# Weight preparation moved between stages and engines in a fused attention and two-layer MoE kernel

## The diff under test

Pieces of layer 2 are begun in the first pair: down sums 4 to 11 of layer 1 are interleaved with eight pieces of layer 2, four pieces per group. The later groups shrink from 18 to 16: in the fourth pair periods 0, 2, 6 (before 0, 2, 4, 6, 8), in the fifth 0, 2, 6 (before 2, 4, 6). The low parts of the last 24 pieces are all on the vector engine (before half on GpSimd). In tile 0, GpSimd's `split_prep_lo` comes after `sum_odd_up` from f = 8 on (before it, before). After the last pair the vector engine's S1 low part is split one step earlier. Two pieces of the first group go one step earlier.

```diff
-PREP = [p for f in range(FC) for p in up_sums(0, f)] + down_sums(0, *range(FC))
+SECOND_LAYER = [(1, kind_, f_, c_, sums_) for f_ in range(FC) for kind_, c_ in (("u", 0), ("u", 1), ("d", 0)) for sums_ in (False, True)]
+PREP = [p for f in range(FC) for p in up_sums(0, f)] + down_sums(0, 0, 1, 2, 3)
+for m_ in range(1, 5):
+    PREP += down_sums(0, 2 * m_ + 2, 2 * m_ + 3) + SECOND_LAYER[2 * m_ - 2:2 * m_]
+PREP += SECOND_LAYER[8:]
 FROM_ODD, ODD_LOADS = 2 * FC, (24, 25)
-for f_ in range(FC):
-    for kind_, c_ in (("u", 0), ("u", 1), ("d", 0)):
-        PREP += [(1, kind_, f_, c_, False), (1, kind_, f_, c_, True)]
 PREP_RING = 4
-PREP_PERIODS = [FC * q + f for q, fs in ((1, range(0, 10, 2)), (2, range(0, 10, 2)), (3, range(0, 10, 2)), (4, (2, 4, 6))) for f in fs]
+PREP_PERIODS = [FC * q + f for q, fs in ((1, range(0, 10, 2)), (2, range(0, 10, 2)), (3, (0, 2, 6)), (4, (0, 2, 6))) for f in fs]
+FROM_PERIODS = len(PREP) - 4 * len(PREP_PERIODS)
+FROM_NORM = len(PREP) - 4 * 6
...
         if k in ODD_LOADS:
-            n, e = 0, k - ODD_LOADS[0]
-            at = (None, 3, 5, 6, 7)
-        elif k < 36:
-            m, e = divmod(k - ODD_LOADS[1] - 1, 2)
-            n, at = 2 * m, (2, 7, 8, 9, 11)
+            e = k - ODD_LOADS[0]
+            n, at = 0, (None, 3 + e, 5 + e, 6 + e, 7 + e)
+        elif k < ODD_LOADS[1] + 3:
+            e = k - ODD_LOADS[1] - 1
+            n, at = 0, (2 + e, 5, 7 + e, 8 + e, 10 + e)
+        elif k < FROM_PERIODS:
+            m, nth = divmod(k - ODD_LOADS[1] - 3, 4)
+            n, at = 2 * m + 2, ((1, 5, 7, 8, 10), (2, 7, 8, 9, 11), (2, None, 8, 9, 11), (2, 8, 9, 10, 12))[nth]
         else:
-            (m, nth), e = divmod(k - 36, 4), 0
-            n = PREP_PERIODS[m]
-            at = ((1, None, 6, 8, 10), (1, 5, 7, 9, 11), (2, None, 8, 9, 11), (2, 8, 9, 10, 12))[nth]
-        steps[k] = [None if a is None else 7 * n + a + e for a in at]
+            m, nth = divmod(k - FROM_PERIODS, 4)
+            n, at = PREP_PERIODS[m], ((1, None, 6, 8, 10), (1, 5, 7, 9, 11), (2, None, 8, 9, 11), (2, 8, 9, 10, 12))[nth]
+        steps[k] = [None if a is None else 7 * n + a for a in at]
...
+PREP_LO_ON_DVE = [k % 2 == 0 or k >= FROM_NORM for k in range(len(PREP))]
...
# vector engine, after the last pair
                 for at, (d, j) in enumerate(left[:7]):
+                    if f == 0 and at == 0:
+                        split_h_lo(g, "S1")
                     if j:
                         gather(d, j)
                     if f == 0 and at == 1:
-                        split_h_lo(g, "S1")
                         split_h_lo(g, "S2")
...
# GpSimd, tile 0
-                if f + 1 < FC:
+                if f + 1 < FC and f < 8:
                     split_prep_lo(2 * f + 3)
                 if f + 2 < FC:
                     sum_odd_up(f + 2)
+                if f + 1 < FC and f >= 8:
+                    split_prep_lo(2 * f + 3)
```

More of the change, by code:

```diff
@@ L100 @@
 PREP_LOAD, PREP_SUM, PREP_HI, PREP_LO, PREP_STORE = range(5)
+PREP_LO_ON_DVE = [k % 2 == 0 or k >= FROM_NORM for k in range(len(PREP))]
+PREP_LO_COUNT = [sum(on == PREP_LO_ON_DVE[k] for on in PREP_LO_ON_DVE[:k + 1]) for k in range(len(PREP))]
 PREP_STORED = [32 * (k // PREP_RING + 1) for k in range(len(PREP))]
@@ L461, in store_prep @@
                 b = k % PREP_RING
-                sp.wait_ge(prep_lo_pool if k % 2 else prep_lo_dve, k // 2 + 1)
+                sp.wait_ge(prep_lo_dve if PREP_LO_ON_DVE[k] else prep_lo_pool, PREP_LO_COUNT[k])
                 to = wu_kept[layer, f, :, c, :, :] if kind == "u" else wd_kept[layer, f, :, :, :]
@@ L1043, in _ @@
                     for k in preps(n, i, PREP_LO):
-                        if k % 2 == 0:
+                        if PREP_LO_ON_DVE[k]:
                             split_prep_lo(k)
@@ L1493, in _ @@
                     for k in preps(n, i, PREP_LO):
-                        if k % 2:
+                        if not PREP_LO_ON_DVE[k]:
                             split_prep_lo(k)
```

## The computation

```python
def attention(q, k, v):                 # (8, 8, 576, 64), chunks of 64
    scores = (1 / sqrt(D)) * q_c @ k_c.T
    attn = exp(scores - max(scores));  attn /= sum(attn) + 1e-9
    return attn @ v_c

def moe(x, w_gate, w_val, w_out):       # x 4608 x 512, d_ff 1536
    g = x @ w_gate
    return (silu(g) * (x @ w_val)) @ w_out

def moe2(x, ..., rms_g):
    return moe(x / sqrt(mean(x * x) + 1e-6) * rms_g, ...)

out = moe2(moe(attention(q, k, v)))
```

## Baseline

| what | value |
|---|---|
| median of 3 runs | 1691.22 us (1689.44 to 1696.3) |
| profiled execution, own time | 1696.34 us |
| span of its profile | 1694.6 us |
| PE busy | 1665.6 us (98%) |
| DVE busy | 1163.5 us (69%) |
| POOL busy | 865.6 us (51%) |
| ACT busy | 860.8 us (51%) |
| DMA moved | 443.76 MB, mean 262 GB/s |

### Its profile

The page is one execution under the profiler, slowest core; times in us unless marked ns, Lnnn a source line. Parts: engine busy times, 40 slices in busy tenths (PEclk is TensorE's granted clock), DMA queues, the critical chain, the costliest instruction groups (busy, mean ns, idle before and its releaser), DMA issues.

```text
span 1694.6 us, 26909 instructions
## 1 busy us (share of the span) xinstructions
PE 1665.6 (98%) x9379; PEld 1358.5 (80%) x9379; DVE 1163.5 (69%) x1688; ACT 860.8 (51%) x1435; POOL 865.6 (51%) x770
## 2 busy tenths in 40 slices
PE   7999999999999999999999999999999999999999
PEld 5777788888888888887778888888888888888787
DVE  5766676876778766867796678767875787565611
ACT  5774665566656666544454545444444444434311
POOL 4676545465555455476755773545445544533200
PEclk9999999999999999999999999999999999999999
DMA  8999876699978988698868986765576556655772
GB/s 295 363 319 354 299 256 231 213 371 321 317 237 306 358 305 282 233 380 302 275 230 303 314 281 208 269 218 193 188 265 216 192 186 239 211 192 191 252 230 79
DMA packets 281126, 443.76 MB, mean 262 GB/s; under 512 B 15136, under 2 KB 171808, under 8 KB 279840
## 3 DMA queue, kind: packets, MB, share of 16 engines
q1 hardware_dynamic: 280992, 442.04, 76.4%
HBM read 352.32 MB, written 89.65 MB: 261 GB/s over the span
## 4 chain that ended last, share of the span: by engine, by line
PE 49%; DVE 2%; issue 0%; ACT 0%; DVEq 0%
PE up_b L687 12%; PE up_e L687 8%; PE up_a L687 8%; PE dn_b L718 6%; PE dn_e L718 4%; PE dn_a L718 4%; PE up_e L728 2%; PE up_a L728 2%; PE dn_a L750 0%; PE dn_b L750 0%; PE dn_e L750 0%; PE att L750 0%; DVE acc L957 0%; DVE xraw L972 0%; DVE h_sum L925 0%
## 5 line engine op out<-in xcount | busy, mean ns | idle before, releaser
L687 PE MATMUL up_b<-x_hi,wu 128*128 128x512 f32 x1152 | 402.1, 390 | 0.0
L687 PE MATMUL up_e<-x_hi,wu 128*128 128x512 f32 x768 | 274.9, 399 | 0.0
L687 PE MATMUL up_a<-x_hi,wu 128*128 128x512 f32 x768 | 267.7, 389 | 0.0
L957 DVE TENSOR_TENSOR acc<-dn_b,acc 128x512 f32<-128x512 f32 x256 | 176.0, 688 | 121.4 <-PE dn_b L718 120.8
L687 PEld LDWEIGHTS up_b<-x_hi,wu 128*128 128x128 f32 x1152 | 216.5, 188 | 45.8 <-DVE h_odd L908 0.5
L718 PE MATMUL dn_b<-h_hi,wd 128*128 128x512 f32 x576 | 224.6, 390 | 0.5 <-DVE acc L957 0.4
L687 PE MATMUL up_b<-x_lo,wu 128*128 128x512 f32 x576 | 224.2, 389 | 0.0
L1195 ACT ACTIVATE gate<-up_b 128x512 f32<-128x512 f32 x96 | 57.4, 598 | 312.6 <-PE up_b L687 312.6
L957 DVE TENSOR_TENSOR acc<-dn_e,acc 128x512 f32<-128x512 f32 x176 | 120.9, 687 | 128.8 <-PE dn_e L718 128.3
L687 PEld LDWEIGHTS up_e<-x_hi,wu 128*128 128x128 f32 x768 | 144.6, 188 | 32.1
L687 PEld LDWEIGHTS up_a<-x_hi,wu 128*128 128x128 f32 x768 | 144.2, 188 | 30.1
(11 more groups left out here) (242 smaller groups left out, 3532.9 us busy)
## 6 DMA issues: line engine op xcount, KB each, us to landing
wu<-wu_kept SPq DMA_DIRECT2D x96, 1024.0 KB, 5.7
wu<-wu_kept SPq DMA_DIRECT2D x96, 768.0 KB, 7.2
wd<-wd_kept SPq DMA_DIRECT2D x96, 512.0 KB, 4.8
wd<-wd_kept SPq DMA_DIRECT2D x108, 384.0 KB, 6.6
wu_kept<-prep SPq DMA_DIRECT2D x96, 256.0 KB, 4.9
wd_kept<-prep SPq DMA_DIRECT2D x48, 256.0 KB, 3.8
prep_raw<-wu_in SPq DMA_DIRECT2D x48, 256.0 KB, 7.0
wu_kept<-ow SPq DMA_DIRECT2D x12, 768.0 KB, 5.1
```

The lines of the kernel that those rows point to most:

```text
L687: mm = pe.matmul(up_ps[BANK_OF[i]][:, :], wu[:, slot, c, wp, W_AT[i], :], (x_hi, x_lo)[xp][:, i, c, :], start=OPENS[i] and c == 0 and z == ...
L957: dve.tensor_tensor(to, dn_ps[of][:, :], to, ALU.add).then_inc(acc_done, 1)
```

## A guess before measuring

TensorE was taken to bound the kernel, busy 1665.6 of 1694.6 us. Gains of 3.8 + 1.6 + 0.8 + 0.6 = 6.8 us, less about 1, gave about 5.8 us from 1691.2: 1685.5 us, between 1680 and 1691.

## Measured

About level: a run takes 0.18% less time than it did.

Twenty runs of each kernel on one chip: the changed kernel takes 1690.1 us in the median (1686.44 to 1696.08), the kernel before 1693.55 us (1689.44 to 1696.3). The ratio is 0.9982, interval 0.9976 to 0.9989: a small gain, about 3 us (0.0018 of 1693). The profiled execution of the changed kernel took 1688.2 us, its span is 1686.4 us; that it lies 8.2 us under the span of before is more than the change. The executions of either kernel spread over 7 to 10 us, and the profile of before is its slowest execution of the twenty (1696.3 us), while that of the changed kernel is one of its faster ones.

The account below looks back on a forecast made before the run.

Parts of the forecast that it names:

- late h_lo waits: Normed pairs: low parts moved off GpSimd end most waits for the vector engine's h_lo, 3.8 of 5.1 us.
- a lack of time on the vector engine: Normed pairs, strongest counter-case: vector engine already busy 19.83 of 20 us, its accumulations come late, about 1694 us.
- new small waits: Whole kernel: a deduction of about 1 us from the summed gain of 6.8 us.
- Tile 0: forecast 2.4 us: Tile 0: moved order takes away 1.6 of 2.75 us of waits; perhaps 0.8 us of clock comes back.
- 0.8 us of clock back: Tile 0, 130 to 140 us and the ten behind: of some 1.8 us lost to clock, perhaps 0.8 returns.
- the store that frees the buffer of the sums: Tile 0: the moved order delays this store, so only 1.6 of 2.75 us of waiting was counted as gain.
- The end: forecast a gain of 0.6 us: After the last pair: the earlier S1 split saves about 0.6 us of the last wait.
- First pair: forecast no stall: First pair: layer 2's pieces add GpSimd, vector and DMA work where TensorE is full; no stall expected.

Follow-up runs that it names:

- eight groups: Kernel before, with only layer 2's low parts in the normed pairs (all eight groups of the old schedule) moved to the vector engine: 1694.04 us, ratio 1.0007.
- a kernel with the same code there: Changed kernel with sums, high and low parts and stores of the first group's two later pieces back in their old steps: 1690.34 us, ratio 0.9983.

## Afterwards

### Why the prediction had the direction right and the size wrong

**The main cause.** The change makes the kernel about 3 us faster (1690.1 against 1693.55 us, ratio 0.9982) because TensorE waits less in the fourth and fifth pair, where norms and weight preparation run together: 1.7 us instead of 4.8 in the profiles, and the two pairs took 348.01 us instead of 352.11. In the profiles most of that comes from the schedule: two groups of weight pieces fewer in those pairs, moved into the first pair. With the schedule alone those pairs took 348.93 us; with the low parts moved alone they took 352.24 us, no less than before, and the kernel was no faster (ratio 1.0007); with everything but the low parts, 0.9988. The times alone do not prove it: the kernel with only the schedule ran at 0.9997 of before (0.9987 to 1.0008), which allows about 2 us of gain and does not show any. So the share of the schedule rests on profiles of one execution each, and on the kernel without the moved low parts.

**Normed pairs: the waits went, the price was missed.** The prediction took 3.8 us of late h_lo waits away (of six waits that it placed in the normed pairs; one of them, 0.68 us, lies at the end of layer 2's last pair), because GpSimd's two low parts (3.00 us at 767 us) would move to the vector engine. Those waits do go. With only the move they fell from 4.4 to 0.9 us. But the vector engine, whose list is executed in order, now has four low parts of a group on it, and the fourth waits for a high part on ScalarE that waits for GpSimd's sums:

```profile
754.48 4.08 DVE L882 TENSOR_TENSOR prep<-prep_raw,prep 128x512 fp32r<-128x512 f32 x3
...
760.54 0.63 ACT L1149 ACTIVATE prep<-prep_raw 128x512 fp32r<-128x512 f32 x1 [4.05 <-POOL prep_raw L1398]
...
761.21 0.85 DVE L882 TENSOR_TENSOR prep<-prep_raw,prep 128x512 fp32r<-128x512 f32 x1 [2.04 <-ACT prep L1149]
...
761.98 0.68 DVE L917 TENSOR_TENSOR h_odd<-up_b,h_odd 128x512 f32<-128x512 f32 x1
...
762.58 0.68 DVE L963 COPY acc<-dn_b 128x512 f32<-128x512 f32 x1
...
762.71 0.50 PE L696 MATMUL up_b<-x_hi,wu 128*128 128x512 f32 x1 [0.72 <-DVE h_odd L917]
```

These are lines of the changed kernel's timeline. The vector engine stands 2.04 us idle for a weight piece of layer 2, with the sum that TensorE needs next right behind it in its list. That is not a lack of time on the vector engine, of which the prediction spoke: when only this fourth low part went back to GpSimd, the 1.7 us of such waits vanished, 1.5 us of h_lo waits came in, and the kernel took 1687.34 us, ratio 0.9968 (five runs; its interval touches that of the changed kernel). The prediction priced the new small waits of all kinds at 1 us; this kind alone was 1.7 us in the changed kernel, 3.2 us with eight groups, and 4.0 us, plus two falls of the clock, in one execution of a kernel with the same code there. What stayed of the gain in these pairs is nearly what the schedule brings without the move (348.93 us).

**Tile 0: forecast 2.4 us, found about 1.0.** The prediction took 1.6 us of waiting away, by moving a low part on GpSimd behind the sums, and gave 0.8 us of clock back. With the reordering alone the waits fell from 2.75 to 1.89 us: the 0.74 us near 126 us went, and the 2.0 us before the last block stayed, 1.89 us. Two things took the place of what was moved. GpSimd stood 1.39 us for the store that frees the buffer of the sums, which the prediction named and sized too small. And the moved low part (1.29 us) only left the sums: it now stands between them and GpSimd's half of the low part of the block that TensorE waits for. In the changed kernel:

```profile
128.84 0.74 POOL L1413 TENSOR_TENSOR prep_raw<-ow_raw,prep_raw 128x256 f32<-128x256 f32 x1
...
129.53 1.29 POOL L1420 TENSOR_TENSOR prep<-prep_raw,prep 128x512 fp32r<-128x512 f32 x1
...
129.68 1.69 DVE L868 TENSOR_TENSOR ow<-ow_raw,ow 128x512 fp32r<-128x512 f32 x1 [1.58 <-POOL prep_raw L1413]
...
130.78 1.71 POOL L1377 TENSOR_TENSOR ow<-ow_raw,ow 128x512 fp32r<-128x512 f32 x1
```

TensorE goes on at 132.59 us, right behind GpSimd's half (130.78 to 132.49), while the vector engine's half was done at 131.37. Before, GpSimd spent 1.25 us standing and 1.36 us on the low part ahead of the sums; now it spends 1.39 us standing ahead of them and 1.29 us on the low part behind, so the way to the block is as long as it was. An order with the low part behind the block's split was not tried. The granted clock of 130 to 150 us was 0.91 before and 0.91 after: nothing was given back.

**The end: forecast a gain of 0.6 us, found none.** Splitting S1 earlier did remove its wait of 0.68 us. The next low part, S2's, became the last to arrive: waits of 0.78 and 0.20 us. From the last period on the kernel took 127.29 us before and 127.24 us after, and 127.29 us with only the two reorderings.

**First pair: forecast no stall, found traded ones.** Waits of the first three pairs were 3.19 us before and 3.76 us after, 4.22 us with the schedule alone. Pieces placed earlier (in the first group the sums of two pieces start two and three steps earlier) make ScalarE wait in its order for sums whose loads have not landed, and h_odd, which TensorE needs, stands behind them (1.71 us near 194 us). Against that the wait of 3.19 us fell to 1.15 us, and the fall of the clock behind it did not come (granted clock of 150 to 180 us 0.94 before, 1.00 after). The pair took 185.13 us against 185.53. In the profiles of five kernels with the new schedule it took between 183.69 and 186.49 us. The second and third pair took 0.6 us more in every kernel with the new schedule (378.6 against 378.0): TensorE starts late at two places near 336 and 341 us, by about 0.3 us each.

**The sum again.** By the stages' lengths in the two profiles the change is worth -1.0 us (end of tile 0), -0.40 (first pair), +0.62 (second and third), -4.10 (normed pairs) and -0.05 (end): -4.9 us. The prediction had -2.4, 0, -3.8, -0.6 and +1.0 for new small waits, together -5.8. So 1.4 us of the gain it forecast in tile 0 and 0.6 us at the end were not there. The rest of the miss, 1.5 to 1.9 us, lies between these two profiles and the twenty runs, whose medians differ by 3.45 us and whose ratio gives 3.05 us. No run shows where it lies, but the normed pairs' 4.10 us are those of one execution: in another, of a kernel with the same code there, two long h_odd waits and two falls of the clock made them 353.40 us, longer than before. How often that comes decides what the normed pairs are worth in the median; the prediction had only the 1 us for new small waits. Of the distance in absolute time, 1690.1 against 1685.5 us, 2.3 us are the start: it took off from 1691.2 us, the median of three runs, where twenty give 1693.55.

That the waits counted by stage (-0.84, +0.57, -3.05, +0.30) also give -3.0 us is chance. They leave the clock out, and a wait costs more than its idle time, as the last section shows.

**What stays open.** How much the moved low parts are worth within the whole (from a loss of about 1 us to a gain of about 3 us, an estimate from the two intervals), and how often an execution of the changed kernel has the long h_odd waits. Its runs spread from 1686.44 to 1696.08 us, and one profile does not show which of them have it. The clock has a part in the spread: the six runs with a mean granted clock of 0.999 took 1686.44 to 1690.72 us, the three with 0.997 took 1691.84 to 1696.08 us. Why in tile 0 the clock fell behind a wait of 2.01 us in one kernel and not behind one of 2.00 us in another was not tried.

### What to carry to other kernels

When every engine executes a fixed list, moving an instruction to a less busy engine also moves its wait: before the move, look at what the instruction waits for and which instruction of the critical path stands behind it in the new list. Move first the work whose inputs are long there, and keep the piece whose input comes last on the engine that can afford to stand. An instruction that is moved behind another is still ahead of all that follow: in tile 0 it left the sums and came to stand before the very split that TensorE waited for. And where a wait is ended by a sum or a split, ask what the next one in line waits for, the buffer's store or the next split: twice here the next cause took the place of the first, and a wait of 2.01 us became 1.91, one of 0.68 us became 0.78.

### What the hardware showed that was not expected

A wait of TensorE of about 2 us can halve its clock, but does not always. In one execution the matmul records went from 0.39 to 0.63 us behind waits of 1.96 and 2.05 us, and the two windows of 20 us show a granted clock of 0.91, a share of time at the lower level of 1.2 GHz. With the kernel before, 1.85 us in the same place left the clock at 1.00. In tile 0 the clock of 130 to 150 us was 0.91 with a wait of 2.01 us (73 matmuls) and 1.00 with one of 2.00 us when only the low parts of the later pairs were moved (80 matmuls). It fell behind 1.91 us in the changed kernel and behind 1.89 us in three others, and not behind 2.02 us in tile 0 or 2.06 us in the first pair of two more. What a fall costs on top of the wait is steadier: from the matmul that ended tile 0's wait to the first pair's first copy it is 11.66 us with the fall (136.81 to 148.47, before) and 10.06 us without it (136.25 to 146.31, low parts moved alone), that is 1.6 us; in the first pair it was 1.5 us, and in the normed pairs 1.6 us (to the second copy behind the wait, 765.07 to 785.65 us against 762.71 to 781.71 us in the changed kernel).

A wait also costs a little more than the idle time that the profile gives it. Around the wait of 1.85 us in the kernel before:

```profile
775.64 0.40 PE L687 MATMUL up_a<-x_hi,wu 128*128 128x512 f32 x1
777.89 0.47 PE L718 MATMUL dn_e<-h_hi,wd 128*128 128x512 f32 x1 [1.85 <-DVE h_lo L941]
778.20 0.40 PE L718 MATMUL dn_e<-h_lo,wd 128*128 128x512 f32 x1
778.43 0.40 PE L718 MATMUL dn_e<-h_hi,wd 128*128 128x512 f32 x1
```

The starts are 2.25 and then 0.31 us apart, where matmuls in a row start 0.23 us apart: 2.10 us were lost, 0.25 us more than 1.85. Before had six waits in the normed pairs and the changed kernel two; four times 0.25 us is 1.0 us, an estimate from these lines, and it is about what lies between the idle time saved there (3.05 us) and the length saved (4.10 us).

The vector engine and GpSimd slowed each other where both worked in SBUF. In the changed kernel at 754 us the vector engine's three low parts took 683, 1773 and 1782 ns, while two products on GpSimd took 1742 and 1767 ns; the shortest of the same operations in this trace are 678 and 1279 ns. The Trainium skill, "SBUF — State Buffer", section "Who interferes with whom", says that a vector instruction with two SBUF inputs and a GpSimd instruction that reads SBUF exclude each other, and the second waits for the first. By that rule each would take the sum of both, 1957 ns, as an estimate from the rows above; the trace has 1742 to 1782, so it agrees in kind and comes a little lower. So a low part moved from GpSimd to the vector engine cost there up to 1.78 us and not 0.68 us.
